# Clustered attention with two mixers: the place of avT's transposes in TensorE's order

**Trace summary.** One profiled execution on the slowest core, in us unless ns is written; L12 is line 12 of the kernel. 1 busy time (PEld: TensorE's weight loads), 2 busy tenths in 40 slices (PEclk: granted clock), 3 DMA queues, 4 the chain that ended last, 5 costly groups with the idle time before them and its releaser, 6 DMA issues.

```text
span 760.4 us, 12500 instructions
## 1 busy us (share of the span) xinstructions
PE 749.3 (99%) x4187; PEld 676.4 (89%) x4187; DVE 554.8 (73%) x865; ACT 386.8 (51%) x702; POOL 266.2 (35%) x278
## 2 busy tenths in 40 slices
PE   8989999999999999999999999999999999999998
PEld 7979999999999898988898889988988989889986
DVE  4789999999999777666777555556955556975554
ACT  4687888888888655343353222344440354423410
POOL 1351332233577522311565212235461244423000
PEclk9999999999999999999999999999999999999999
DMA  9735354444534013422111022111211111341002
GB/s 310 179 106 147 97 126 104 115 118 102 128 91 123 1 57 114 144 83 76 55 56 56 29 68 71 56 56 56 83 29 56 55 57 56 100 150 56 28 29 83
DMA packets 64043, 66.65 MB, mean 88 GB/s; under 512 B 6400, under 2 KB 53824, under 8 KB 64000
## 3 DMA queue, kind: packets, MB, share of 16 engines
q1 hardware_dynamic: 63856, 66.05, 30.4%
q10 hardware_dynamic: 144, 0.03, 0.0%
HBM read 42.27 MB, written 4.72 MB: 62 GB/s over the span
## 4 chain that ended last, share of the span: by engine, by line
PE 92%; DVE 3%; SPq 1%; ACT 1%; DMA 1%; issue 1%; POOL 0%; ACTq 0%
PE bank L1257 30%; PE bank L1235 25%; PE back L781 7%; PE front L677 4%; PE back L799 4%; PE back L801 4%; PE front L680 4%; PE bank L1161 2%; PE bank L1176 2%; PE front L701 2%; PE bank L1207 2%; PE back L739 1%; PE bank L1187 1%; PE back L810 1%; SPq L285 1%; PE bank L1130 1%
## 5 line engine op out<-in xcount | busy, mean ns | idle before, releaser
L1397 ACT ACTIVATE qT_hi<-h 128x768 fp32r<-128x768 f32 x52 | 44.0, 846 | 221.9 <-DVE h L1594 168.7
L1257 PE MATMUL bank<-w_hi,kT_hi 128*128 128x512 f32 x336 | 133.2, 396 | 0.0
L1257 PE MATMUL bank<-w_lo,qT_hi 128*128 128x512 f32 x336 | 132.6, 395 | 0.0
L1257 PE MATMUL bank<-w_hi,qT_hi 128*128 128x512 f32 x336 | 131.5, 391 | 0.1
L1235 PE MATMUL bank<-bc_lo,a_hi 128*128 128x384 f32 x364 | 122.5, 337 | 0.0
L1235 PE MATMUL bank<-bc_hi,a_hi 128*128 128x384 f32 x364 | 122.4, 336 | 0.0
L1235 PE MATMUL bank<-bc_hi,a_lo 128*128 128x384 f32 x364 | 121.8, 335 | 0.0
L1594 DVE TENSOR_TENSOR h<-bank,h 128x384 f32<-128x384 f32 x130 | 69.6, 551 | 53.1 <-PE bank L1235 53.0
L1069 POOL TENSOR_TENSOR a_raw<-a_raw 128x256 f32<-128x256 f32 x26 | 24.6, 945 | 237.2 <-DMA a_raw<-in_moe_w_ch_dram 237.2
L1582 DVE SCALAR_TENSOR_TENSOR kT_hi<-h,qT_hi 128x768 fp32r<-128x768 f32 x52 | 65.4, 1259 | 54.2 <-ACT qT_hi L1397 54.1
L632 DVE TENSOR_TENSOR pT_lo<-back,pT_hi 128x384 fp32r<-128x384 f32 x192 | 97.9, 551 | 5.5 <-ACT pT_hi L531 2.6
(11 more groups left out here) (166 smaller groups left out, 1400.3 us busy)
## 6 DMA issues: line engine op xcount, KB each, us to landing
a_raw<-in_moe_w_ch_dram SPq DMA_DIRECT2D x56, 256.0 KB, 3.2
w_raw<-in_moe_w_ch_dram SPq DMA_DIRECT2D x56, 256.0 KB, 2.7
Q<-qT_hi SPq DMA_DIRECT2D x64, 96.0 KB, 2.2
K<-kT_hi SPq DMA_DIRECT2D x64, 96.0 KB, 2.2
q_raw<-in_q_dram SPq DMA_DIRECT2D x8, 384.0 KB, 5.4
k_raw<-in_k_dram SPq DMA_DIRECT2D x8, 384.0 KB, 6.7
Q<-qT_lo SPq DMA_DIRECT2D x32, 96.0 KB, 2.1
K<-kT_lo SPq DMA_DIRECT2D x32, 96.0 KB, 2.1
```

Of the source, the lines that this page charges most:

```text
L1257: last = nc.tensor.matmul(acc[k][:, :], y[hs_at(n)][:, e, k * P:(k + 1) * P], w[n % 2][:, e, :], start=(start and i == 0), stop=(stop and ...
L1397: nc.scalar.activation(hs_hi[0][:, e, :], h[:, e, :], ACT.Relu).then_inc(hs_hi_made, 1)
```

**Old kernel.**

| what | value |
|---|---|
| median of 3 runs | 762.73 us (762.28 to 763.36) |
| profiled execution, its own time | 762.38 us |
| span of that execution in the profile | 760.4 us |
| PE busy | 749.3 us (99%) |
| DVE busy | 554.8 us (73%) |
| ACT busy | 386.8 us (51%) |
| share of the chain that ended last, PE / DVE | 92% / 3% |
| avT transposes (L810) in the trace | 96, from 59.7 to 267.5 us |

**Task.**

```python
q_assign = np.argmax(np.einsum('bhsd,hcd->bhsc', q_n, c_n), axis=-1)
k_assign = np.argmax(np.einsum('bhsd,hcd->bhsc', k_n, c_n), axis=-1)
mask = q_assign[:, :, :, None] == k_assign[:, :, None, :]
scores = scale * np.matmul(q, k.transpose(0, 1, 3, 2))
scores = np.where(mask, scores, -1000000000.0)
scores = scores - np.max(scores, axis=-1, keepdims=True)
attn = np.exp(scores)
attn = attn / (np.sum(attn, axis=-1, keepdims=True) + 1e-09)
attn_out = np.matmul(attn, v)
# x = attn_out as (B, S, 512); then x = _moe_ref(x, ...); out = _moe2_ref(x, ...)
```

**Modification.** In `pair_steps` the step "F" is put into the list behind "AV" and "T" of the same tile, in place of ahead of them. No part 0 tile has an "AV" step, so the order around a group's first tile goes from S, F, T to S, T, F. The orders of the other engines stay as they are.

```diff
@@ -62,15 +62,14 @@
         G, part = t // GT, t % GT
         if t + 2 < TPP or not last:
             steps.append(("S", t + 2, 0))
-        if part == 0 and not (first and G < 2):
-            steps.append(("F", G - 2, 0))
-
         before, after = {0: ([], []), 1: ([0], [1]), 2: ([2], [])}[part]
         if first and G == 0:
             before, after = [], []
         elif first and t == GT + 1:
             before, after = [], [0, 1]
         steps += [("AV", G - 1, p) for p in before] + [("T", t, 0)] + [("AV", G - 1, p) for p in after]
+        if part == 0 and not (first and G < 2):
+            steps.append(("F", G - 2, 0))
         if last and t == TPP - 2:
             steps.append(("MIX", 0, 0))
```

**Outcome.** The kernel now needs 0.81% more time.

The changed kernel takes 768.48 us (median of 6 runs, 768.23 to 770.13), the kernel before 762.64 us (6 runs, 762.06 to 763.36): ratio 1.0081, 95% interval 1.0069 to 1.0094. It is slower by about 6 us. The span of the profiled execution grew from 760.4 to 766.4 us.

A forecast was written before the change was run, and what follows sets the result against it. In attention PE runs without a gap and DVE has little to spare (26.62 of 28.00 us busy). About 0.06 us a group, 30 times, adds 1.8 us, with no gain counted: 764.5 us, range 762.0 to 768.0.

The forecast's parts named there:

- slower by over 0.2%: Whole kernel: the outcome given chance 0.48, against 0.40 for within 0.2% and 0.12 for faster by over 0.2%.
- PE's own work stays the same, only waits can move the end: Attention stage: the change removes and adds no instruction, so PE's work is unchanged and only waits can change the time.
- The next product into av_bank waits for the copy to av, which costs 0.03 to 0.09 us a group: Group's first product: copy ends near 134.45 to 134.50, weight load at 134.47 has no slack; 0.03 to 0.09 us a group.
- A late pT_hi delays VectorE, PE sees it at the bank of its second three transposes, and the two overlap: ACT, DVE, then PE: pT_hi and pT_lo 0.3 to 0.4 us later; overlaps the copy's wait, so not added in full.
- 0.06 us a group, 30 times, +1.8 us: Attention groups: both overlapping waits together cost about 0.06 us in each of 30 groups, +1.8 us in all.
- The gain of 1.2 us in waits for avT is not counted: PE's waits for avT, 1.2 us in all, go; counted as nothing because late avT also means late pT_lo.

**Why the prediction was wrong.**

The prediction was 764.5 us, range 762.0 to 768.0; the kernel takes 768.48 us. The direction was right and the likeliest outcome too, slower by over 0.2%; the size was off by a factor of three.

*PE's own work stays the same, only waits can move the end.* Right. With the two waits gone the new order runs at 6.616 us a group against 6.626 before. In these groups the transposes' place costs nothing by itself.

*The next product into av_bank waits for the copy to av, which costs 0.03 to 0.09 us a group.* The right wait, mis-sized: this is the step that failed. It is PE's wait, ahead of the first product of a group, for ScalarE's copy out of the bank into which the moved transposes write. Taking this wait away in the new order lowers a group from 6.830 to 6.685 us, so it carries 0.145 of the 0.204 us a group; the same edit in the old order changes nothing (6.626). It is the main cause of the measured outcome, shown for the steady groups; on the whole time the edit gave back only 1.7 of 5.8 us (766.78 us). The last pair kept the wait in that run, and what makes up the rest of the loss outside the steady groups was not separated. Three terms were taken too short, all in the path from the start of the six transposes, past the moved ones, to the weight load. It took 1.66 us before, was to take 1.69 to 1.75, and takes 1.90, 2.00, 1.83 and 1.82 in the four groups of a pair, 1.89 on average. The group of 2.00 and the next one (141.79 to 143.62):

- avT's transposes were put 0.6 us behind the start of the six others. They come 0.69 behind (134.84 to 135.53). The 0.6 was a guess at six transposes; the old trace had the answer, as the six that stood ahead of scores used the weight path for 0.69 to 0.75 us.
- From their start to the copy it was reckoned 0.55 us, the 0.49 of the transposes and a hand-over of 0.06. It takes 0.60 (135.53 to 136.13), and 0.53 in the next group.
- From the copy's end to the weight load it was reckoned 0.06. In the loop over the middle pairs it takes 0.12 to 0.13 in three of four groups and 0.22 in the second. With the deciding wait put last in program order, the 0.22 became 0.12.

The 0.06 is not too short everywhere. In the last pair, written out behind the loop, the new kernel loads the same weights 0.05 us behind the copy's end (259.65 to 259.70), after 0.82 us of standing still, and the kernel before does so too (253.52 to 253.57). VectorE, in the loop of the kernel before, starts a row maximum 0.04 us behind PE's scores (137.51 to 137.55) after 0.20 us of waiting. So neither standing still nor the number of waits accounts for the 0.12 to 0.22 by itself. In the loop every wait is for a count that grows with the pair, in the last pair for a fixed one; whether that is the reason was not tried and stays open.

*A late pT_hi delays VectorE, PE sees it at the bank of its second three transposes, and the two overlap.* Right in mechanism; the prediction gave it no size of its own. pT_hi was to come 0.3 to 0.4 us later and comes 0.52 later (1.68 us behind the start of the first transposing step, 134.84 to 136.52, before 1.16). Made alone in the old order, with pT_hi some 0.5 us later, it costs 0.073 us a group (765.21 us, ratio 1.0026). With the bank's hand-over gone in the new order, 0.059 us a group stay, and the transposes then take 0.88 us and not 0.75. In the new kernel itself this wait hardly shows on PE (0.7 us in two places from 70 to 260 us), since PE is held up earlier in the group by the copy to av. With pT_hi made early a group fell by 0.105 us, but the copy to av ended 0.09 us sooner in that kernel, and the path to the product's load was 0.11 shorter on average. That accounts for all of it, so the trace gives no sign that the late pT_hi adds anything while the product's wait is there at full size: the two seem to overlap, as predicted. No run isolates it.

*0.06 us a group, 30 times, +1.8 us.* The measured figure is 0.204 in twelve steady groups and 6.0 us in all in the profile.

*The gain of 1.2 us in waits for avT is not counted.* Right: from 70 to 260 us that wait is gone, and no gain from it shows in the time.

The Trainium skill, page "PSUM — Partial Sum Buffer", section "PSUM bank collisions raise a hardware error", says to guard PSUM with semaphores by bank and quadrant, not by address, since two engines in one bank and quadrant at once collide even on different bytes. The kernel obeys it: PE waits for the whole copy, not for the first of its three blocks, and all eight banks are in use, so there is none to give to avT's transposes. No run here tried a partial hand-over.

**What to carry to other kernels.**

A buffer that three engines hand round (PE writes, VectorE reads, PE writes, ScalarE reads, PE writes) has a period of its own. Before a reorder is called neutral, write down the whole loop from the moved step to the next instruction that needs the buffer, with each hand-over taken from rows of that same wait in that same part of the program: the one from the copy to the weight load was 0.05 us in the last pair and 0.12 to 0.22 in the loop. The order of several waits ahead of one instruction is worth a try and a measurement; it is no rule. The deciding wait put last took 0.10 us off one group in four of the loop and added 0.07 to groups of the last pair.

**What the runs showed that was not expected.**

Order among the waits of one instruction changes the time, and not always one way. In the second group of a pair, PE stood still with a wait for the copy to av, one for v and one for pT_lo in that order, and loaded weights 0.22 us after the copy's end (136.62 to 136.84); with the copy's wait last it was 0.12 (136.34 to 136.46). In the last pair the same change made 0.05 (259.65 to 259.70) into 0.12 (259.00 to 259.12). On the steady groups the two reorderings together, PE's and ScalarE's, are worth 0.058 us each group, and on the whole time 0.6 us, no clear difference.

A wait can be listed as "issue", idle with no releaser, though a semaphore holds the engine: 6.3 us of "issue" ahead of the first product vanished when its wait for the copy to av was removed.

Removing one of two waits in a loop gives back only what separates them: the product's wait removed lowered a group by 0.145 us, and the rest appeared at another instruction, 0.13 us at the six transposes of the next tile in the group looked at (0.88 us in place of 0.75), 0.059 a group in all.
